# Fused FFT and feed-forward kernel: w_in loaded earlier, w_out later and in eighths, one weight transform moved ahead of the first unit

## The edit

Transfers: the last quarter of `w_in` is issued ahead of the store of the last slots of `a_first`; the first half of `w_out` is issued behind the loads of `a_in`, the store of `um`, the load of the first `u_mid` and the store of `w_mid`, and ahead of the load of `e_mid`. Computing: `w_out` is rounded and split in eight parts (two slices of FF each) where it was four; part 0 stands in the first three units, and parts 1 to 7 behind units 3, 5, ... 15 of the first batch; none stands ahead of the units any more. The weight transform 6 goes ahead of unit 0, transform 7 stays behind layer 1 of unit 0, with its rounding and its split (it was 6 there, and 7 behind layer 1 of unit 1).

```diff
--- before.py
+++ after.py
@@ -70,7 +70,10 @@
 WEIGHTS = [(odd, q) for odd in (1, 0) for q in range(4)]
 WARM_UP = 2
 LAG = 3
-WO_PARTS = LAG + 1
+
+
+WO_PARTS = 8
+WO_AFTER = {2 * k + 1: k for k in range(1, WO_PARTS)}
 SEED = LAG
 
 
@@ -341,15 +344,15 @@
             load_win(1)
             store_a_first(slice(0, FIRST_ROWS), 0, 4)
             load_win(2)
+            load_win(3)
             store_a_first(slice(0, FIRST_ROWS), 4, SLOTS)
-            load_win(3)
-            load_wout(0)
             load_a(0, 0, stored=32)
             store_um()
             store_a_first(slice(FIRST_ROWS, ROWS), 0, SLOTS)
             sp.wait_ge(um_stored, 16)
             load_mid(0, 0)
             store_w_mid()
+            load_wout(0)
             load_e_mid()
             load_wout(1)
             load_mid(0, 1)
@@ -624,12 +627,13 @@
                 half, used, _, _ = ring_slot(UV_SLOT + parity)
                 dft64_tile(0, parity, half, used, 0)
             transform_weights(5)
+            transform_weights(6)
             pe.wait_ge(eo_lo_ready, 5)
             for r in range(LAG):
                 half, used, _, _ = ring_slot(FIRST_SLOT + r)
                 layer1(0, r, half, used, ring_slot(UV_SLOT + 1))
-                if r < 2:
-                    transform_weights(6 + r)
+                if r == 0:
+                    transform_weights(7)
 
             def batch(b, jobs):
                 for kind, arg in jobs:
@@ -736,19 +740,17 @@
             copy_mid(um[:, :], UM_SLOT)
             round_eo(2)
             round_eo(3)
-            round_wo(0)
             round_eo(4)
             for parity in range(2):
                 half, _, _, fill = ring_slot(UV_SLOT + parity)
                 round_uv(0, 0, parity, half, fill)
-            round_wo(1)
             round_eo(5)
+            round_eo(6)
+            round_wo(0)
             for r in range(LAG):
                 half, _, read, _ = ring_slot(FIRST_SLOT + r)
-                if r < 2:
-                    round_eo(6 + r)
-                if r > 0:
-                    round_wo(1 + r)
+                if r == 0:
+                    round_eo(7)
                 silu(0, r, half, read)
 
             def batch(b, jobs):
@@ -758,6 +760,8 @@
                         if arg % FB == LAG - 1 and arg > FB:
                             copy_acc(b, arg // FB - 1, jobs is LAST_JOBS)
                         silu(b, arg, half, read, jobs is LAST_JOBS)
+                        if b == 0 and arg in WO_AFTER:
+                            round_wo(WO_AFTER[arg])
                     elif kind == "dft47":
                         copy_a(b + 1, arg, half, fill)
                     else:
@@ -836,12 +840,11 @@
                     dve.nop().then_inc(xc_ready, end - first)
             for t in range(4):
                 split_eo(t)
-            split_wo(0)
             split_eo(4)
             for parity in range(2):
                 split_uv(0, 0, parity, (UV_SLOT + parity) % 2, 0)
-            split_wo(1)
             split_eo(5)
+            split_eo(6)
 
             dve.nop().then_inc(acc_read_dve, 2)
             for a in range(2, 4):
@@ -852,10 +855,10 @@
             dve.wait_ge(e_mid_loaded, 16)
             for r in range(LAG):
                 make_h(0, r, (FIRST_SLOT + r) % 2, FIRST_SLOT + r + 1)
-                if r < 2:
-                    split_eo(6 + r)
-                if r > 0:
-                    split_wo(1 + r)
+                if r == 0:
+                    split_eo(7)
+                if r == 1:
+                    split_wo(0)
 
             def batch(b, jobs):
                 for kind, arg in jobs:
@@ -864,6 +867,8 @@
                         make_h(b, arg, half, fill, jobs is LAST_JOBS)
                         if arg % FB == LAG - 1 and arg > FB:
                             copy_acc(b, arg // FB - 1, jobs is LAST_JOBS)
+                        if b == 0 and arg in WO_AFTER:
+                            split_wo(WO_AFTER[arg])
                     elif kind != "dft47":
                         split_uv(b, arg % TILES, int(kind == "odd"), half, b * TILES + arg)
```

## What the kernel has to compute

```python
def _attn_ref(x):                       # x: (4, 3008, 256) f32
    X = np.fft.fft(x, axis=1)
    X = np.fft.fft(X, axis=2)
    return X.real.astype(np.float32)

def _moe_ref(x, w_in, w_out):           # x: (12032, 256), w_in: (256, 2048), w_out: (2048, 256)
    h = x @ w_in
    g = h * (1.0 / (1.0 + np.exp(-h)))
    return (g @ w_out).astype(np.float32)
```

## Baseline

| what | value |
|---|---|
| time, median of 3 | 855.35 us (854.71 to 856.44) |
| profiled execution: time, span | 854.92 us, 853.1 us |
| PE busy | 842.5 us (99%) |
| POOL, DVE, ACT busy | 540.5, 437.2, 431.8 us (63%, 51%, 51%) |
| DMA, mean over the span | 67 GB/s |
| granted TensorE clock | 1.00 |

### Profiler output for the unedited kernel

The page is one execution under the profiler, slowest core; times in us unless marked ns, Lnnn a source line. Parts: engine busy times, 40 slices in busy tenths (PEclk is TensorE's granted clock), DMA queues, the critical chain, the costliest instruction groups (busy, mean ns, idle before and its releaser), DMA issues.

```text
span 853.1 us, 10120 instructions
## 1 busy us (share of the span) xinstructions
PE 842.5 (99%) x3848; PEld 694.7 (81%) x3848; DVE 437.2 (51%) x659; ACT 431.8 (51%) x477; POOL 540.5 (63%) x304
## 2 busy tenths in 40 slices
PE   7899999999999999999999999999999999999998
PEld 6478878888878788887878888888888888888998
DVE  5475445454545455555445554555554555545553
ACT  2474554455455545445554555554545544554553
POOL 1079977557997646898755555555665566555554
PEclk9999999999999999999999999999999999999999
DMA  8752031224103124201320200150300300100101
GB/s 291 233 173 69 5 108 47 60 79 156 50 5 121 51 64 142 93 25 41 115 60 25 87 1 1 50 169 1 111 1 0 97 1 0 50 1 1 50 0 38
DMA packets 36318, 56.98 MB, mean 67 GB/s; under 512 B 5565, under 2 KB 17997, under 8 KB 36269
## 3 DMA queue, kind: packets, MB, share of 16 engines
q1 hardware_dynamic: 36270, 56.34, 20.6%
HBM read 33.14 MB, written 23.18 MB: 66 GB/s over the span
## 4 chain that ended last, share of the span: by engine, by line
PE 94%; DMA 3%; DVE 1%; ACT 1%; issue 1%; SPq 0%; DVEq 0%
PE acc L546 20%; PE acc L552 20%; PE acc L548 20%; PE ring L513 10%; PE ring L514 10%; PE ring L515 10%; PE ring L508 2%; PE ring L473 2%; DMA xin<-x_dev 1%; DMA mid_rows<-um 1%; DMA w_mid<-mid_row 0%; PE ring L495 0%; DMA e_mid<-w_mid 0%; DMA a_scr<-a_first 0%; SPq L267 0%
## 5 line engine op out<-in xcount | busy, mean ns | idle before, releaser
L429 POOL TENSOR_TENSOR g_lo<-g,g_hi 128x1024 fp32r<-128x1024 f32 (+1 forms) x192 | 453.5, 2362 | 290.2 <-ACT g_hi L692 289.1
L690 ACT ACTIVATE g<-h 128x1024 f32<-128x1024 f32 (+1 forms) x192 | 200.3, 1043 | 376.7 <-DVE h L796 375.3
L791 DVE SCALAR_TENSOR_TENSOR base<-u_mid,e_mid,ring 128x512 f32<-128x512 f32 (+1 forms) x192 | 141.3, 736 | 324.9 <-PE ring L515 323.5
L552 PE MATMUL acc<-g_lo,wo_hi 128*128 128x512 f32 (+1 forms) x768 | 295.7, 385 | 0.0
L546 PE MATMUL acc<-g_hi,wo_hi 128*128 128x512 f32 (+1 forms) x768 | 295.5, 385 | 0.0
L548 PE MATMUL acc<-g_hi,wo_lo 128*128 128x512 f32 (+1 forms) x768 | 295.5, 385 | 0.0
L692 ACT ACTIVATE g_hi<-h 128x1024 fp32r<-128x1024 f32 (+1 forms) x192 | 197.0, 1026 | 0.3 <-PE acc L552 0.3
L552 PEld LDWEIGHTS acc<-g_lo,wo_hi 128*128 128x128 f32 x768 | 144.1, 188 | 27.8 <-POOL g_lo L429 0.3
L548 PEld LDWEIGHTS acc<-g_hi,wo_lo 128*128 128x128 f32 x768 | 144.1, 188 | 27.3
L546 PEld LDWEIGHTS acc<-g_hi,wo_hi 128*128 128x128 f32 x768 | 144.1, 188 | 27.3
L795 DVE TENSOR_TENSOR h<-base,ring 128x512 f32<-128x512 f32 (+1 forms) x192 | 129.9, 677 | 6.6
(11 more groups left out here) (57 smaller groups left out, 436.0 us busy)
## 6 DMA issues: line engine op xcount, KB each, us to landing
xin<-x_dev SPq DMA_DIRECT2D x28, 512.0 KB, 6.4
out_t<-out_sb SPq DMA_DIRECT2D x44, 256.0 KB, 3.0
a_in<-a_scr SPq DMA_DIRECT2D x48, 128.0 KB, 2.5
far<-uv SPq DMA_DIRECT2D x16, 240.5 KB, 2.8
uv<-far SPq DMA_DIRECT2D x3, 1024.0 KB, 7.8
a_scr<-a_out SPq DMA_DIRECT2D x6, 480.0 KB
a_scr<-a_out SPq DMA_DIRECT2D x6, 360.0 KB
win<-w_in SPq DMA_DIRECT2D x4, 512.0 KB, 6.3
```

The source lines that it names most:

```text
L429: nc.gpsimd.tensor_tensor(g_lo[n % LAG][:, :, w], g[:, r % 2, :, w], g_hi[n % LAG][:, :, w].bitcast(f32), ALU.subtract).then_inc(g_lo_read ...
L552: end = nc.tensor.matmul(acc[:, a, cols], wo_hi[:, f, w], g_lo[n % LAG][:, s, cols], start=False, stop=f == FB - 1)
L690: nc.scalar.activation(g[:, r % 2, :, w], h[:, r % 2, :, w], ACT.Silu)
L791: nc.vector.scalar_tensor_tensor(base[:, r % 2, w], u_mid[j][:, w], e_mid[:, f:f + 1], ring[:, half, 0, w], ALU.mult, ALU.add).then_inc(ba ...
```

## On the chip

New time over old: 1.0057, so slower.

The changed kernel takes 859.85 us (median of 6, 858.82 to 860.76); the kernel before, run beside it, 855.5 us (854.35 to 856.44). The ratio is 1.0057, 95% interval 1.0047 to 1.0068: slower by about 4.4 us, where 2.2 us less had been forecast.

A forecast was written before the change was run, and what follows sets the result against it. Only the first 50 us were taken to matter, TensorE being busy almost without a gap behind them; unit 4 starting earlier, with w_out's parts counted as nothing, gave 855.35 - 2.2 = 853.1 us, range 851.9 to 855.3.

The forecast's parts named there:

- The step that failed: Seven w_out parts among the units: ScalarE about 0.5, VectorE 0.7 us every second unit of 4.2 us, counted as nothing.
- The second step: Start of the kernel: e_mid lands at 37 to 38 us, so base of unit 0 starts at 38.2, 2.1 us earlier.
- h of unit 1: First units: ready at 43.5 us, somewhat delayed by transform 7 and its split; layer 1 of unit 3 starts then.
- the way to lose: e_mid, behind the whole first half of w_out, lands only at 41 us; base of unit 0 starts later, about 856.2 us.
- The waits for w_in and a_in: TensorE's early idle time, 0.83 us for w_in's last quarter and 1.38 us for a_in, laid to a full queue.
- the 64-point step: Ahead of the units, after transforms 3 and 4 (27.5 to 31.2 us) with a_in there by then: ends at 33 us.
- transforms 5 and 6: Weight transforms behind the 64-point step, 1.85 us each: end at 36.7 us.
- layer 1 of unit 0: First unit, behind transforms 5 and 6: ends at 38.2 us.
- um came by: Queue at the start: um expected at about 31 us, where its row had lasted until about 33.6 us.
- w_mid by: Queue behind um: w_mid expected at 34.3 us.
- the start of unit 4: Layer 1 of unit 4 starts at 47.7 us instead of 50.05, 2.3 us less; the time moves by as much.
- the 1.4 us that VectorE had waited for e_mid: Kernel before: VectorE waits for e_mid until 40.34 us, layer 1 of unit 0 said to have ended some 1.4 us before.

## Looking back

### Why the prediction was wrong

The kernel came out at 859.85 us against 855.5 before (ratio 1.0057, interval 1.0047 to 1.0068); 853.1 us, in a range of 851.9 to 855.3, had been forecast.

**The main cause: seven small VectorE instructions stand in the middle of the chain that feeds TensorE, each behind ScalarE and behind GpSimd.** After the change VectorE splits (makes the low part of) part k of w_out right behind h of unit 2k + 1. The split needs ScalarE's rounding, which stands behind the two silu instructions of the same unit, and these need h; so VectorE stands 2.60 us, each time. And just then GpSimd is at work, at unit 3 on the low part of the same silu. The split of 0.69 us then takes up to 2.82 us, and in all eight cases, part 0 included, ends about 0.55 us behind a GpSimd instruction that had been running. At unit 3 this costs VectorE 5.4 us, TensorE has no slack for it, stands 3.35 us, and runs most of the next 4.15 us at 1.2 GHz (granted clock 0.61).

The proof: the kernel before with only the eighths took 859.16 us beside 854.44 (ratio 1.0052); the changed kernel with only VectorE's splits moved one unit later took 855.59 beside 854.44 (1.0012), and the stall was gone.

**The step that failed.** "The seven parts cost ScalarE about 0.5 and VectorE 0.7 us in every second unit, in which both have half their time free; I count nothing." The term that was put at nothing came to 3.2 us between units 4 and 5, and 1.4 us of low clock behind them. The sizes were near (0.61 and, unhindered, 0.69 us), and the share of free time was right (ScalarE busy 50%, VectorE 52%). But free time on an engine that works in program order is of use only if the instruction can run when it is reached. Here it can't, since the silu and the rounding that it waits for start only when VectorE's own h is done. With the rounding put ahead of the silu the wait fell to 0.62 us, the stall from 3.35 to 1.04 us, the time to 856.19 beside 855.32. With the splits cut to an eighth of their elements the first still took 2.36 us and the stall 2.88; the time was 858.94 beside 855.32 (ratio 1.0031, 1.0019 to 1.0042). So it was mainly order; the amount had a part, some 1 us in the traces. And with e_mid issued first and the splits one unit later, the first split took 2.86 us behind GpSimd and no stall came of it: it takes the wait and the block together, in that place. The kernel before had shown the second half of this already: two splits of 1,024 elements among its first units took 2.10 and 1.45 us, the two ahead of them 1.23 each, and the longer ones ended about 1.1 us behind a GpSimd instruction.

The Trainium skill has the rule for that half, "SBUF — State Buffer", section "Who interferes with whom": a VectorE instruction with both inputs in SBUF contends with a GpSimd instruction that reads SBUF; the pair of ports that they share is an exclusive lock, and the order of issue decides who is blocked. The traces agree, in durations: the split has both inputs in SBUF and ends 0.55 us (512 elements) or 0.09 us (64 elements) behind GpSimd. h and base of VectorE, which read the PSUM ring, keep their 0.68 to 0.75 us beside the same GpSimd instructions.

**The second step: e_mid at 37 to 38 us.** It landed at 40.8, and h of unit 1 was ready at 45.7 where 43.5 had been forecast. The prediction named this as the way to lose, at 856.2 us, but put it outside its range. The first MB of w_out stood in front of the transfer, which took 6.2 us instead of 2.9, and TensorE stood 2.65 us. With e_mid issued ahead of both MB of w_out it took 3.1 us, that wait went (one of 1.72 us came at the next unit, as w_out was late) and unit 4 started 2.4 us sooner, but the time was 860.3 beside 854.44 (ratio 1.0052, interval 1.0029 to 1.0075): the stall of 3.34 us at unit 5 was still there. This mistake is real and is not the main one; what it costs by itself in the final time is left open, since the interval holds both nothing and 2 us.

**What was right.** The waits for w_in and a_in went, the 64-point step ended at 32.6 us (33 forecast), transforms 5 and 6 at 36.0 (36.7), layer 1 of unit 0 at 37.4 (38.2); um came by 30.65 (31), w_mid by 34.6 (34.3). Behind unit 8 nothing changed. Two small slips changed little: the start of unit 4 was worked out as 2.3 us sooner and entered as 2.2, and the 1.4 us that VectorE had waited for e_mid in the kernel before were read as the time since the end of layer 1 of unit 0, which was 1.7 us.

With both faults mended (e_mid first, splits one unit later) the time was 855.2 beside 854.44, ratio 0.9994 to 1.0016. So the forecast gain of 2.2 us isn't there even then: in its trace unit 8 starts only 1.1 us sooner, as ScalarE stands 2.4 us for w_out, which now comes late, with the rounding of transform 7 behind it.

**The clock.** No term of the sum stood for it. Of the 5.8 us by which the spans of the two profiled executions differ, 1.42 lie between units 5 and 6, where the granted clock was low after the stall of 3.35 us. It isn't needed for the loss: the fastest execution of the changed kernel, with a mean granted clock of 1.000, took 858.82 us.

### What to carry to other kernels

Before small work is moved into the "free half" of an engine that works in program order, ask for each instruction when its last input is made, counted from the engine's own output; if it comes from a neighbour that waits for you, put it one turn later, or its producer one turn earlier. Ask also what GpSimd does at that moment if both inputs lie in SBUF. And a load of a few KB (8 KB here) on which the first unit hangs is better issued ahead of megabytes than behind one of them: that took 3.1 us off its landing here, though what it gave in the final time isn't shown.

### What the runs showed of the hardware

- A VectorE subtraction of two SBUF operands took from 0.69 to 2.86 us for the same 128x512, by how much of a GpSimd instruction it had to outlast (0.69 in the kernel with the rounding first, 2.86 in the one with both edits). The time shows as VectorE busy; the chain of waits calls it "issue".
- It works the other way, too. In the kernel after, a split began at 85.23 us, while GpSimd's L422 was running, and ended at 86.44. GpSimd's next instruction, L423, which began in between, took 1.21 us; the same line took 0.74 at 97.90, with no split beside it (timeline of GpSimd):

```profile
85.14 0.75 POOL L422 TENSOR_TENSOR xc<-xeo 120x256 f32<-120x256 f32 x1
85.83 1.21 POOL L423 TENSOR_TENSOR xc<-xeo 120x256 f32<-120x256 f32 x1
...
97.90 0.74 POOL L423 TENSOR_TENSOR xc<-xeo 120x256 f32<-120x256 f32 x1
```

- TensorE's clock after a stall was not a matter of its length alone. After 3.35 and 3.05 us idle it fell (0.61 and, for 8 us, 0.56 to 0.59 granted); after 2.65 us it fell in the changed kernel (0.65 from 44 to 48 us) and after 2.37 us in the one with small splits (0.75 from 40 to 44, 0.82 from 44 to 48 us), but after 2.51 us in the one with the rounding first it stayed at 1.00.
- A load of 8 KB (e_mid) took 6.2 to 7.0 us from issue to landing where 1 MB of w_out had been issued 2.3 to 3.1 us ahead of it (four kernels), and 2.8 to 3.2 us where it had not (the other four).
